# Opening of an attention and expert kernel: the second unit's rk load is issued earlier, and more small matmuls stand between the attention matmuls

### What does this kernel compute?

```python
def _attn_ref(r, k, v, w, u):            # B, H, S, D = 4, 8, 768, 48
    for t in range(S):
        cur = einsum('bhd,bhe->bhde', u[None] * kt, vt)
        y[:, :, t] = einsum('bhd,bhde->bhe', rt, state + cur)
        state = w[None, :, :, None] * state + einsum('bhd,bhe->bhde', kt, vt)

def _moe_ref(x, w_in, w_out):            # 3072 x 384, 2048 wide
    h = maximum(x @ w_in, 0.0)
    return h * h @ w_out

# _moe2_ref: logits = x @ w_gate, a greedy assignment with room for 384 tokens
# an expert, then the same form of layer (1024 wide) with the expert's weights
```

### What does the change do?

It moves one load and changes the number of small matmuls. The load of the second unit's `rk` is issued right behind the loads of the first unit, ahead of `urow`, `ident` and `upper`; its `tok` stays where it was. The first group of small matmuls has 108 instead of 72, the group in each of the four units 8 instead of 6. A group of 8 is added ahead of the first unit's y, and one behind the scores in each of the first two rounds of the loop.

```diff
--- before.py
+++ after.py
@@ -44,7 +44,7 @@
 
 
 
-WARM_UP = (72, 6, 16)
+WARM_UP = (108, 8, 16)
 STIR = 10
 EARLY = NT - BATCH
 LATE = BATCH
@@ -441,11 +441,17 @@
 
         @block.sync
         def _(sp):
-            def load_unit(u, rslot, tslot):
+            def load_rk(u, rslot):
                 sp.dma_start(rk[0:KP, rslot, :, :, :].rearrange("p a b i -> p (a b i)"),
                              rk_in[u, :, :]).then_inc(ld_rk[rslot], 16)
+
+            def load_tok(u, tslot):
                 sp.dma_start(tok[:, tslot, :, :].rearrange("p a d -> p (a d)"),
                              tok_in[u, :, :]).then_inc(ld_tok[tslot], 16)
+
+            def load_unit(u, rslot, tslot):
+                load_rk(u, rslot)
+                load_tok(u, tslot)
 
             def load_weights(n):
                 if n >= 2:
@@ -457,13 +463,14 @@
             sp.dma_start(wT[0:HDIM, :], wT_in[0]).then_inc(ld_w, 16)
             sp.dma_start(wT[HP:KP, :], wT_in[1]).then_inc(ld_w, 16)
             load_unit(0, 0, 0)
+            load_rk(1, 1)
             sp.dma_start(urow[:, :], urow_in.partition_broadcast(128)).then_inc(ld_urow, 16)
             sp.dma_start(ident[:, :], ident_in).then_inc(ld_masks, 16)
             sp.dma_start(upper[:, :], upper_in).then_inc(ld_masks, 16)
-            load_unit(1, 1, 1)
+            load_tok(1, 1)
             for b in range(2, BATCH):
                 sp.dma_start(opening_rk(b)[0:KP].rearrange("p a b i -> p (a b i)"), rk_in[b, :, :]).then_inc(ld_late[b % 2], 16)
-                sp.dma_start(tok[:, b, :, :].rearrange("p a d -> p (a d)"), tok_in[b, :, :]).then_inc(ld_tok[b], 16)
+                load_tok(b, b)
             load_weights(0)
             sp.dma_start(pcol[:, :], pcol_in).then_inc(ld_const, 16)
             sp.dma_start(rows[:, :], rows_in.partition_broadcast(128)).then_inc(ld_const, 16)
@@ -1270,12 +1277,14 @@
                 ins = nc.tensor.transpose(ACC[1][:, p * KP:(p + 1) * KP], etab[:, p, :], ident[0:KP, 0:KP])
             ins.then_inc(tab_mm, 1)
             opening_at_scores(1)
+            warm_up(WARM_UP[1], ACC[2])
             for b in range(BATCH):
                 opening_y(b)
                 opening_state(b)
                 warm_up(WARM_UP[1], ACC[2])
                 if b + 2 < BATCH:
                     opening_at_scores(b + 2)
+                    warm_up(WARM_UP[1], ACC[2])
                 if b == 0:
                     pe.wait_ge(wt_done, 2)
                 opening_transpose(b)
```

### Where does the old version spend its time?

How to read it: one execution, slowest core, us unless ns; L and a number is a source line. 1 busy time by engine, 2 the same in 40 slices (tenths; PEclk the granted TensorE clock), 3 DMA queues, 4 the chain that set the end, 5 groups by cost and what they waited for, 6 DMA issues and landing times.

```text
span 870.8 us, 15642 instructions
## 1 busy us (share of the span) xinstructions
PE 838.8 (96%) x6129; PEld 726.0 (83%) x6129; DVE 507.2 (58%) x1136; ACT 264.9 (30%) x490; POOL 222.3 (26%) x193
## 2 busy tenths in 40 slices
PE   7999999999999999999999999979999999999795
PEld 6988888888888888888888888868888889989795
DVE  5577646666666665666665444556667657756220
ACT  1243324333333333334333444301122122122221
POOL 4533333333333333332321300001112111122111
PEclk7599999999999999999999999979999999999898
DMA  8445125566565556556564455417457466565830
GB/s 250 135 153 157 47 76 177 192 202 199 167 216 182 193 179 202 189 193 216 178 203 154 165 178 198 158 38 258 161 197 251 176 216 219 199 225 176 334 131 27
DMA packets 62905, 156.05 MB, mean 179 GB/s; under 512 B 8304, under 2 KB 11760, under 8 KB 62832
## 3 DMA queue, kind: packets, MB, share of 16 engines
q1 hardware_dynamic: 56304, 140.90, 47.7%
q0 software_dynamic: 3072, 9.44, 3.3%
q10 hardware_dynamic: 3456, 4.72, 1.5%
HBM read 103.65 MB, written 51.38 MB: 178 GB/s over the span
## 4 chain that ended last, share of the span: by engine, by line
PE 83%; DMA 8%; DVE 3%; issue 2%; SPq 2%; POOL 1%; ACT 1%; POOLq 0%; ACTq 0%; DVEq 0%
PE ACC L1352 24%; PE U L1339 23%; PE U L1480 8%; PE ACC L1493 8%; DMA stage<-in_ew 5%; PE P L1311 4%; PE P L1224 3%; PE P L1308 2%; PE P L1412 2%; DMA rk<-x_rows,rowidx 2%; PE P L1255 2%; PE P L1327 1%; PE P L1233 1%; SPq L548 1%; PE P L1240 1%
## 5 line engine op out<-in xcount | busy, mean ns | idle before, releaser
L886 DVE TENSOR_TENSOR hr<-hr 128x512 f32<-128x512 f32 x96 | 71.5, 744 | 115.1 <-ACT hr L683 114.7
L683 ACT ACTIVATE hr<-U 128x512 f32<-128x512 f32 x96 | 57.3, 597 | 224.8 <-PE U L1339 224.8
L1352 PE MATMUL ACC<-HH,WH 128*128 128x512 f32 x282 | 117.7, 417 | 0.0
L1339 PE MATMUL U<-XH,WH 128*128 128x512 f32 x288 | 114.4, 397 | 0.0
L1339 PE MATMUL U<-XL,WH 128*128 128x512 f32 x288 | 114.2, 397 | 0.0
L1339 PE MATMUL U<-XH,WL 128*128 128x512 f32 x288 | 114.1, 396 | 0.0
L1352 PE MATMUL ACC<-HH,WL 128*128 128x512 f32 x282 | 111.6, 396 | 0.0
L1352 PE MATMUL ACC<-HL,WH 128*128 128x512 f32 x282 | 111.5, 395 | 0.0
L589 POOL TENSOR_TENSOR tok<-tok,sdiag 128x384 f32<-128x384 f32 x24 | 29.9, 1247 | 242.7 <-DVE sdiag L867 242.7
L896 DVE TENSOR_TENSOR HL<-hr,HH 128x512 fp32r<-128x512 f32 x96 | 75.0, 781 | 21.8 <-ACT HH L667 21.6
L667 ACT ACTIVATE HH<-hr 128x512 fp32r<-128x512 f32 x96 | 60.7, 632 | 84.9 <-DVE hr L886 84.9
(11 more groups left out here) (199 smaller groups left out, 1560.4 us busy)
## 6 DMA issues: line engine op xcount, KB each, us to landing
stage<-in_ew SPq DMA_DIRECT2D x80, 256.0 KB, 3.1
split_high<-stage SPq DMA_DIRECT2D x80, 256.0 KB, 2.0
split_low<-stage SPq DMA_DIRECT2D x80, 256.0 KB, 2.0
WH<-split_high SPq DMA_DIRECT2D x40, 512.0 KB, 5.6
WL<-split_low SPq DMA_DIRECT2D x40, 512.0 KB, 6.2
tok<-in_tok SPq DMA_DIRECT2D x24, 576.0 KB, 6.0
rk<-in_rk SPq DMA_DIRECT2D x22, 448.0 KB, 5.2
stage<-in_dw SPq DMA_DIRECT2D x8, 768.0 KB, 4.3
```

Source lines behind the costliest of these rows:

```text
L683: nc.scalar.activation(hr[:, s % 2, :], U[s % 2][:, :], ACT.Relu).then_inc(relu_done, 1)
L886: tt(hr[:, s % 2, :], hr[:, s % 2, :], hr[:, s % 2, :], ALU.mult).then_inc(sq_done, 1)
L1339: ins = mm(U[s % 2][:, :], w_up((WH, WL)[a], k, s), (XH, XL)[b][:, q, k, :], start=(n == 0), stop=(n == 3 * KT - 1))
L1352: ins = mm(ACC[j][:, :], w_down((WH, WL)[a], s, j), (HH, HL)[b][:, s % HRING, :], start=(s == 0 and a == b), stop=(s == NF1 - 1 and a == 1))
```

### What were the times without the change?

| what | us |
|---|---|
| median of three runs (lowest, highest) | 868.86 (868.59, 869.13) |
| the profiled execution, its own time | 872.64 |
| its span in the profile | 870.8 |
| TensorE busy | 838.8 (96%) |
| VectorE busy | 507.2 (58%) |
| ScalarE busy | 264.9 (30%) |
| GpSimd busy | 222.3 (26%) |
| last idle time of TensorE in the opening ends | 13.13 |
| first matmul of the first block starts | 43.32 |

### What happened to the run time?

| | before | after |
|---|---|---|
| median, us | 868.86 | 863.66 |
| lowest to highest, us | 867.52 to 871.33 | 858.73 to 872.44 |
| executions | 19 | 19 |
| profiled execution, its own time, us | 872.64 | 871.37 |
| its span, us | 870.8 | 869.6 |

A forecast was written before the change was run, and what follows sets the result against it. TensorE at half clock was taken to bound the opening; the block would start at 11.4 + 16.8 + 2.4 = 30.6 us, 12.7 us earlier, less some 3 us given back: 9.7 us gained, 859.2 us, range 856.5 to 869.5 us.

The forecast's parts named there:

- If the clock stays up: Opening, from the second unit's scores: TensorE work at full clock takes 0.56 of its time, 30.2 us becoming 16.8 us.
- Waits and a late fall give back some 3 us: Opening: GpSimd, VectorE, loads and a late clock fall in units three and four take back some 3 us.
- the sum for a clock that stays up: First block's start: 11.4 + 16.8 + 2.4 = 30.6 us, 12.7 us earlier, before the 3 us given back.
- A fall half way: Opening: the clock drops partway through, giving 862 to 867 us; no chance of its own stated.
- The 36 matmuls fill the first hole almost exactly: Between warm-up and first scores: 36 extra small matmuls fill TensorE's 2.04 us idle stretch almost exactly.
- The load brings the second scores 1.7 us forward, to 11.4 us: Second unit: rk load issued four places earlier, scaling from near 9.5 us, scores at 11.4 us, 1.7 us earlier.
- 32 added small matmuls cost 2.4 to 4.4 us: Opening, behind the second scores' start: 32 added small matmuls cost 4.4 us at half clock, 2.4 us at full.
- The other side: Opening: thin attention matmuls drop the clock early, 4.4 us added against 1.7 us gained: 871.5 us; slower 0.16.

### Why was the prediction right in direction and too large in size?

The prediction was 859.2 us with a range of 856.5 to 869.5 us; the median is 863.66 us. The gain is 5.2 us where 9.7 us were forecast. The mechanism was right; the term for what is given back was too small.

**The main cause is TensorE's clock in the opening.** Before the change it was at half from 10.7 us until the first block had begun; the change holds it up for longer, by a different amount in each execution. Over the 19 executions of the changed kernel the time falls by 7.0 us for each 0.01 of mean granted clock, correlation -0.97. At an equal clock the changed kernel is not the quicker one: its four executions at 0.969 to 0.974 took 868.69 to 872.44 us, and the 21 of the kernel before at 0.969 to 0.974 had a median of 868.95 us. But 15 of the changed kernel's 19 executions reach 0.976 or more, and only 2 of 50 of the kernel before. With only the remaining hole of 2.4 us filled by 40 matmuls that compute nothing, the clock stayed full in the profiled opening, the first block started at 34.34 us instead of 41.94 us, and the time was 861.02 us with all six executions at a clock of 0.982 or more. The mean clock is that of the whole span, and the third layer spends some 10 to 21 us at half clock as well in the eight profiles, so part of the scatter is not the opening's.

**"If the clock stays up": right, and rightly priced.** The factor between the two clocks was taken as 0.56; the attention matmuls of y take 1.88 us where they took 3.49 us (0.54). The block was to start at 30.6 us, plus some 3 us for other engines, 33.6 us; with the clock held throughout it started at 34.34 us. That is 9.0 us earlier than before the change, and the median with the clock held lay 8.4 us under the kernel before (861.02 against 869.39 us), of 9.7 us forecast. The two quickest executions of the change, 858.73 and 858.80 us at a mean clock of 0.988, came out as this case was priced, but neither of them was profiled.

**"Waits and a late fall give back some 3 us": the term that was too small.** From the sum for a clock that stays up, 12.7 us, the prediction took 3 us for the other engines, the loads and a late fall of the clock in units three and four. By the median it was 7.5 us (12.7 less 5.2); in the profiled execution the first block started 11.3 us later than the sum without this term (41.94 against 30.6 us). What made the difference in the profile is an earlier fall than was priced, just ahead of the second unit's y. The prediction looked at the two holes on either side of the first unit's scores and not at the next one, ahead of the third unit's scores, whose `rk` landed only at 16.0 us and was scaled by 18.0 us. At full clock TensorE comes there early and stands idle for 2.4 us; in the profiled execution the clock fell some 1.7 us later. With that hole filled the clock stayed up and the block started at 34.34 us. A fall half way stood in a side sentence of the prediction, at 862 to 867 us; that side case is the median.

**"The 36 matmuls fill the first hole almost exactly": right as to the hole, and too much was expected of it.** The small matmuls run at about half rate until the clock first rises, and that moment differs. Added alone, they put the first scores at 8.70 us instead of 8.57 us; in the changed kernel's profile, where the rise came late, they lasted until 9.66 us and put them at 9.58 us. Added alone, they brought 1.6 us (868.02 against 869.64 us), and the clock fell some 4 us later, behind the next hole. Leaving only them out of the change still gave 865.25 us.

**"The load brings the second scores 1.7 us forward, to 11.4 us": right.** They start at 11.21 us. The load was issued three places earlier, not four, and its 7.23 us had been counted from the start of its issue, not from the end; the scaling started at 9.04 us where 9.5 us were taken. `ident` and `upper` do land later. With the load alone the kernel took 867.89 us against 869.64 us; in its profile the clock fell near 11.4 us all the same, and the first block started 2.5 us earlier, by the shorter way. With the load put back to its old place the change kept 1.8 us of its gain (867.61 against 869.39 us), which its interval does not tell from nothing. By these medians the clock lasts in many executions only when the load and the small matmuls come together.

**"32 added small matmuls cost 2.4 to 4.4 us": right as a cost, if a little high.** A group of eight took 0.62 us at full clock and 1.03 us at half, and about 0.46 and 0.83 us from its start to the start of what followed it. But without them the change took 866.17 us, not less; the ratio of 0.9962 without them against 0.9942 with them leaves open whether they pay.

**The other side**, an early fall with 871.5 us, came about as a time: executions of 871.37 and 872.44 us are among the 19. They are few. The first of them is the profiled one, and its clock fell at 19.8 us, not early; it reached 871.37 us with a third layer that was slow as well.

The parts act on different holes of one stretch, so their gains do not add up. A rule for which hole brings the clock down does not come out of the runs. In the profiles it fell near or behind holes of 2.0 to 2.9 us in four kernels, and after 1.73 and 0.71 us close together with the load alone; it stayed up past single holes of 1.0 to 1.4 us; and behind the same hole of 1.54 us, ahead of a transpose, it fell in two profiles and held in a third. What stays open is that, and how the 5.2 us divide between the shorter way and the clock, since each part changes both.

### What carries over to other kernels?

Where filler matmuls are to hold TensorE's clock through a thin stretch, look for every hole up to the dense work, including those that appear only once the engine runs at full clock: closing the first alone moved the fall by some 4 us in its profile. Closing the one of 2.4 us that the change had left took off another 0.3% by the ratios (their intervals overlap), and six executions lay 4.3 us apart where the 19 had lain 13.7 us apart. A kernel whose clock is on the edge has to be timed many times: one pair of profiles showed 1.3 us of a gain of 5.2 us. Compare executions at equal clock too: here that showed that the changed kernel gains nothing unless its clock is higher. Filler ahead of a wait that is there anyway cost next to nothing: with 40 matmuls of it the next scores started 0.2 us later in the profile.

### What did the runs show of the hardware?

TensorE can be busy without a pause and stay at half clock: in the kernel before from 13.13 us to 43.32 us, with matmuls of 48 and 128 columns, at a granted clock of 0.50 throughout. The clock was full again from about 44.8 us (the kernel before, all engines):

```profile
42.00:44.00 2.00, 2.00 (x17) 1.90 (x16) 0.56 (x1) 0.38 (x1) 1.07 (x2) 0.50 0.98 402
44.00:46.00 2.00, 2.00 (x9) 1.54 (x7) 0.00 (x0) 0.00 (x0) 0.00 (x0) 0.80 0.59 242
```

The Trainium skill, page "TensorE: Matmul & The Clock Gate", section "Part 1: The HAM clock gate", gives being busy as the condition for the full clock; by the busy time of the profile this was not enough here, and the clock came back only behind the 16 small matmuls and the first dense matmuls of the block.

The moment at which the clock rises at the start differs between executions. Busy time of TensorE by stretch, the kernel before and then the changed one, both in their first group of small matmuls:

```profile
3.00:4.00 1.00, 1.00 (x13) 1.00 0.54 193
4.00:5.00 1.00, 1.00 (x22) 1.00 1.05 379
```
```profile
5.00:6.00 1.00, 1.00 (x13) 1.00 1.02 401
6.00:7.00 1.00, 1.00 (x19) 1.00 1.01 349
```

22 matmuls in 1 us follow on 13 (one that crosses the edge of a stretch counts in both). The rate goes up just before 4 us in the one and just after 6 us in the other. The same section says that the chip's look at the activity runs freely and does not start with the kernel, so that the moment varies. That it varies the two traces bear out; they lie some 2.2 us apart, more than the half microsecond either way that the page gives. It might also be why executions of one kernel differ in their mean clock, and why the clock fell behind a hole of 1.54 us in two profiles and not in a third, which was not tested. The granted clock of the rows is 1.00 from the first microsecond, when the matmuls ran at about half the later rate: ahead of the first change of clock that row can't be relied on, and the number of matmuls in a microsecond can.
